# Decayed attention, a cosine network and slot experts on one core: the attention as twelve steps per quad, the high part of the gate on ScalarE

## What was changed

The constants LAG and RING keep their value of 2. The attention becomes twelve steps per quad and starts in slots -7 and 1, counted from the tile before its own; the first quads of tile 1 have a list of slots of their own. On TensorE `mlp_down` moves ahead of the attention and post. The cast to `g_hi` moves from VectorE to ScalarE and stands ahead of the next block's turns; the turns are written into `ang`, and GpSimd's low part moves to the top of the next slot. The diagonal is no longer summed from token rows: GpSimd multiplies r by k by channel, TensorE multiplies that with columns of u into PSUM, and one predicated copy writes all twelve blocks. The loads of r and k by token go. Several small VectorE instructions go or are merged, a state that starts anew is neither kept nor multiplied, and the softmax weights are divided once for seven tiles behind the loop. SyncE issues `load_quad` ahead of `move_y`. `r_end`, `ptot`, `wmax`, `flags` and `diag` get a buffer for each quad.

```diff
-QUAD_SLOT = [0, 6]
+QUAD_SLOT = [-7, 1]
+QUAD_STEPS = 12
+SECOND_SLOTS = [[-2, -2, -1, -1, 0, 1, 2, 3, 4, 5, 6, 7], [1, 5, 3, 4, 7, 8, 9, 10, 10, 11, 12, 13]]
-USES = ["flag", "kt0", "kt1", "a01h0", "a01h1", "a2h0", "a2h1", "yp0", "yp1"]
+USES = ["kt0", "kt1", "a01h0", "a01h1", "flag", "a2h0", "a2h1", "yp0", "yp1"]
-POST_SLOT = 4
+POST_SLOT = 2
+def slot_of(T, q, step):
+    return SECOND_SLOTS[q][step] if T == 1 else (T - 1) * SLOTS + QUAD_SLOT[q] + step
+def carries(T):
+    return T % 2 == 1
...
             def load_quad(T, q):
-                y_read(sp, T - 1, q)
+                wait(sp, a_done, T - 1, QUADS, q + 1)
...
             def load_tokens(T, q):
-                wait(sp, diag_done, T, QUADS, q)
-                sp.dma_start(r_tok[:, :, :, :], rtok_d[T, q]).then_inc(rk_in, 16)
-                sp.dma_start(k_tok[:, :, :, :], ktok_d[T, q]).then_inc(rk_in, 16)
+                y_made(sp, T - 1, q)
                 sp.dma_start(v_tok[q][:, :, :, :], vtok_d[T, q]).then_inc(v_in[q], 16)
...
                 for q in range(QUADS):
+                    load_quad(T + 1, q)
                     move_y(T, q)
-                    load_quad(T + 1, q)
                     load_tokens(T + 1, q)
...
             def diagonal(T, q, step):
-                if step == 0:
-                    wait(pool, rk_in, T - 1, 32 * QUADS, 32 * (q + 1))
-                    reading_product(T, q, r_tok, k_tok)
+                if step == 5:
+                    wait(pool, kr_in[q], T - 1, 32, 32)
+                    reading_product(T, q)
...
+            def reading_product(T, q):
+                wait(pool, diag_made, T, QUADS, q)
+                g.tensor_tensor(rk[:, :], rT[q][:, :], kT[q][:, :], ALU.mult).then_inc(rk_done, 1)
...
                 for slot in range(SLOTS):
+                    low(*((mid, slot - 1) if slot else (mid - 1, NF - 1)))
+                    for T, q, step in quads_at(mid, slot):
+                        diagonal(T, q, step)
...
             def first_tile():
                 act.wait_ge(consts, NCONST)
+                first_diagonal(0, (0, 1, 2))
                 first_keys(0)
-                first_diagonal(0, (0, 1))
                 first_keys(1)
-                first_diagonal(0, (2,))
                 first_states(0)
                 high_of_weights(0)
                 first_diagonal(1, (0, 1, 2))
...
                     wait(act, h_full, T, NF, f + 1)
-                    a.activation(turns[f % 2][:, :], hb[f % 2][:, 0:TT], ACT.Copy, scale=1.0 / PI2).then_inc(turns_done, 1)
+                    wait(act, glo_done, T, NF, f - 1)
+                    a.activation(ang[f % 2][:, :].bitcast(I32), hb[f % 2][:, 0:TT], ACT.Copy, scale=1.0 / PI2).then_inc(turns_done, 1)
+
+            def high(T, f):
+                wait(act, g_done, T, NF, f + 1)
+                wait(act, y_step, T, NF, f + 1 - RING)
+                a.copy(g_hi[(T * NF + f) % RING][:, :], ang[f % 2][:, :]).then_inc(ghi_done, 1)
...
+                    for T, q, step in quads_at(mid, slot):
+                        attention_out(T, q, step)
+                    if slot:
+                        high(mid, slot - 1)
+                    elif late is not None:
+                        high(late, NF - 1)
+                    mlp(mid, slot)
+                    if mid < NT - 1:
+                        x_out(mid + 1, slot)
+                    mlp_sine(mid, slot)
+                    for T, q, step in quads_at(mid, slot):
+                        attention(T, q, step)
...
+                if step == 7:
+                    j = use_of(q, "flag")
+                    bank = take(T, j)
+                    wait(pe, flag_done, T, QUADS, q + 1)
+                    t.matmul(bank[0:1, 0:FLAGS], ones[:, 0:1], flags[q][:, :], start=True, stop=True, skip_group_check=True)
+                    diagonal(T, q, bank, DIAG_AT).then_inc(ab_full[bank_of(j)], 1)
+                    pe.sem_inc(diag_made, 1)
...
+            def diagonal(T, q, bank, at):
+                wait(pe, rk_done, T, QUADS, q + 1)
+                if T == 0:
+                    pe.wait_ge(u_in, 32)
+                for c in range(CH):
+                    for pp in range(PAIRS):
+                        m = 2 * (c * PAIRS + pp)
+                        last = t.matmul(bank[:, at + m:at + m + 2], rk[:, pp * TT + c * P:pp * TT + (c + 1) * P], u_cols[:, q, pp, :],
+                                        start=True, stop=True, skip_group_check=True)
+                return last
...
-                for c, (side, col) in enumerate(KV_AT):
+                for c, (side, col) in enumerate(KV_AT[:CH - 1] if carries(T) else KV_AT):
...
-                    if mid is not None:
-                        mlp(mid, slot)
-                    if att is not None:
-                        for q in range(QUADS):
-                            attention(att, q, slot - QUAD_SLOT[q])
+                    mlp(mid, slot)
+                    mlp_down(mid, slot - LAG)
+                    for T, q, step in quads_at(mid, slot):
+                        attention(T, q, step)
                     if late is not None:
                         post(late, slot - POST_SLOT)
-                    if mid is not None:
-                        mlp_down(mid, slot - LAG)
...
-            pe.wait_ge(post_done, NT - 1)
+            pe.wait_ge(c_ready, 1)
...
             def scale(T, q, start):
...
+                v.scalar_tensor_tensor(sigma[q][:, :], ptot[q][:, :], P_LEAST, ptot[q][:, :], ALU.is_lt, ALU.max).then_inc(chain, nth(own))
                 chained()
+                v.reciprocal(start[:, ::P], sigma[q][:, :]).then_inc(chain, nth(own))
...
             def attention(T, q, step):
                 if step == 0:
+                    decays(T, q)
                 if step == 2:
+                    scale(T, q, seed)
+                    bounds(q)
+                if step == 3:
+                    prefix(T, q, seed)
+                if step == 4:
+                    reading(T, q)
+                if step == 9:
...
+            def attention_late(T, q, step):
+                if step == 7:
...
+                    v.copy_predicated(
+                        A[:, :, :, :, :].rearrange("p h c a n -> p h (c a) n"),
+                        ident[:, :].bitcast(I32).rearrange("p (a b n) -> p a b n", a=1, b=1).broadcast_to([P, 2, CHUNKS, P]),
+                        ab[b][:, DIAG_AT:DIAG_AT + 2 * CHUNKS].rearrange("p (m h a) -> p h m a", h=2, a=1).broadcast_to([P, 2, CHUNKS, P]))\
...
                 for slot in range(SLOTS):
+                    for T, q, step in quads_at(mid, slot):
+                        settle(T, q, step)
+                    angle(mid, slot)
+                    if mid < NT - 1:
+                        x_low(mid + 1, slot)
+                    for T, q, step in quads_at(mid, slot):
+                        attention(T, q, step)
+                    gate(mid, slot)
+                    for T, q, step in quads_at(mid, slot):
+                        attention_late(T, q, step)
...
             first_tile()
+            for slot in range(FIRST_SLOT, 0):
+                for T, q, step in quads_at(0, slot):
+                    attention(T, q, step)
...
+            dve.wait_ge(exp_done, 3 * (NT - 1))
+            divide(slice(0, (NT - 1) * CH), c_early, c_ready)
```

499 lines of the change are left out of this document (225 added, 274 removed).

## What the kernel has to compute

```python
state = 0                                   # 48 x 48 for each batch and head
for t in range(768):
    y[t] = r[t] @ (state + outer(u * k[t], v[t]))
    state = w[t][:, None] * state + outer(k[t], v[t])
h = x @ w_in                                # x: y as (3072, 384), w_in: (384, 2048)
x = (h * cos(h)) @ w_out                    # w_out: (2048, 384)
logits = x @ phi                            # phi: (384, 32)
slots = softmax(logits, over rows).T @ x    # 32 slots
out = softmax(logits, over slots) @ experts(slots)   # relu(s @ w1[e]) @ w2[e]
```

## Baseline

| | us |
|---|---|
| median of 3 runs | 706.64 |
| lowest, highest | 704.84, 707.95 |
| the profiled execution's own time | 708.85 |
| its span, first to last instruction | 707.1 |

### Profiler output for the unedited kernel

One profiled execution on the slowest core, in us unless ns is written; L12 is line 12 of the kernel. 1 busy time (PEld: TensorE's weight loads), 2 busy tenths in 40 slices (PEclk: granted clock), 3 DMA queues, 4 the chain that ended last, 5 costly groups with the idle time before them and its releaser, 6 DMA issues.

```text
span 707.1 us, 12771 instructions
## 1 busy us (share of the span) xinstructions
PE 602.1 (85%) x4719; PEld 532.1 (75%) x4719; DVE 501.3 (71%) x1262; ACT 325.4 (46%) x712; POOL 224.8 (32%) x195
## 2 busy tenths in 40 slices
PE   1637878979998999899988999799989999997894
PEld 1526767969887888788877889698878889986263
DVE  8837897497949895889579876978497955443223
ACT  1545533534563546454644464345634465563112
POOL 3243553334224331433243423342143312222000
PEclk9967999999999999999999999999999999999798
DMA  9963013310421041214031133104310007986248
GB/s 318 326 194 117 9 43 115 108 51 7 153 100 57 2 157 32 80 47 135 24 106 51 37 122 107 51 9 149 108 50 2 18 18 274 390 320 209 68 169 268
DMA packets 47463, 81.39 MB, mean 115 GB/s; under 512 B 4256, under 2 KB 29984, under 8 KB 47392
## 3 DMA queue, kind: packets, MB, share of 16 engines
q1 hardware_dynamic: 47392, 80.48, 33.8%
HBM read 71.02 MB, written 4.72 MB: 107 GB/s over the span
## 4 chain that ended last, share of the span: by engine, by line
PE 57%; DVE 24%; ACT 8%; issue 5%; DMA 3%; SPq 1%; DVEq 0%; POOL 0%; ACTq 0%; POOLq 0%
PE yb L1020 20%; PE hb L1005 18%; DVE zs L1243 4%; PE ab L855 3%; DVE ang L1476 3%; PE ab L880 3%; PE ab L874 3%; DVE r_end L1279 2%; DVE ang L1484 2%; DVE A L1319 2%; DMA over_att<-w_dram 2%; PE ab L893 1%; DVE tmp L1260 1%; ACT turns L716 1%; ACT L740 1%
## 5 line engine op out<-in xcount | busy, mean ns | idle before, releaser
L595 POOL TENSOR_TENSOR g_lo<-ang,g_hi 128x384 fp32r<-128x384 f32 x128 | 132.1, 1032 | 387.6 <-DVE g_hi L1489 387.6
L1005 PE MATMUL hb<-x_hi,win 128*128 128x384 f32 x768 | 220.9, 342 | 34.6 <-DVE ang L1484 22.1
L1020 PE MATMUL yb<-wout,g_hi 128*128 128x384 f32 x768 | 207.4, 351 | 1.2 <-POOL g_lo L595 1.2
L1005 PEld LDWEIGHTS hb<-x_hi,win 128*128 128x128 f32 x768 | 142.6, 190 | 43.1 <-DVE ang L1484 27.9
L722 ACT ACTIVATE ang<-ang 128x384 f32<-128x384 f32 x128 | 67.2, 525 | 171.0 <-DVE ang L1476 170.9
L1020 PEld LDWEIGHTS yb<-wout,g_hi 128*128 128x128 f32 x768 | 134.7, 190 | 12.6 <-issue 7.2
L1020 PE MATMUL yb<-wout,g_lo 128*128 128x384 f32 x384 | 130.1, 339 | 0.0
L1005 PE MATMUL hb<-x_lo,win 128*128 128x384 f32 x384 | 129.7, 338 | 0.0
L716 ACT ACTIVATE turns<-hb 128x384 int32<-128x384 f32 x128 | 62.8, 491 | 116.0 <-PE hb L1005 115.9
L1476 DVE SCALAR_TENSOR_TENSOR ang<-turns,hb 128x384 f32<-128x384 int32 x128 | 70.6, 552 | 62.7 <-ACT turns L716 62.3
L1484 DVE SCALAR_TENSOR_TENSOR ang<-ang,hb 128x384 f32<-128x384 f32 x128 | 70.0, 547 | 46.6 <-ACT ang L724 46.6
(11 more groups left out here) (248 smaller groups left out, 720.9 us busy)
## 6 DMA issues: line engine op xcount, KB each, us to landing
over_att<-w_dram SPq DMA_DIRECT2D x8, 1536.0 KB, 12.7
zs<-zs_dram SPq DMA_DIRECT2D x16, 384.0 KB, 3.6
zp<-zp_dram SPq DMA_DIRECT2D x16, 384.0 KB, 3.9
kT<-k_by_channel_dram SPq DMA_DIRECT2D x16, 384.0 KB, 5.0
rT<-r_by_channel_dram SPq DMA_DIRECT2D x16, 384.0 KB, 6.1
over_win<-w_dram SPq DMA_DIRECT2D x4, 1536.0 KB, 12.4
over_wout<-w_dram SPq DMA_DIRECT2D x4, 1536.0 KB, 8.3
r_tok<-r_by_token_dram SPq DMA_DIRECT2D x16, 288.0 KB, 5.6
```

The lines of the kernel that those rows point to most:

```text
L595: g.tensor_tensor(g_lo[f % RING][:, :], ang[f % 2][:, :], g_hi[f % RING][:, :].bitcast(F32), ALU.subtract).then_inc(glo_done, 1)
L1005: last = t.matmul(hb[f % 2][:, 0:TT], win[:, f, w, k, :], x[:, k, :], start=(n == 0), stop=(n == 3 * DK - 1))
L1020: last = t.matmul(yb[c][:, 0:DM], gx[f % RING][:, c * P:(c + 1) * P], wout[:, f, w, :], start=(f == 0 and n == 0), stop=(f == NF - 1 and n ...
```

## Measured

The kernel now needs 4.8% less time.

| | us |
|---|---|
| before, median of 4 runs beside it | 707.05 |
| after, median of 4 runs (672.03 to 674.59) | 672.74 |
| ratio of after to before | 0.9523, interval 0.9494 to 0.9553 |
| the profiled execution's own time, its span | 674.59, 672.9 |

The change makes the kernel faster by 34 us, 4.8%; the forecast was 671.0. The total came out nearly as forecast, its parts did not. The windows of after, cut as the earlier trace rows are: the start, tiles 0, 2, 6 and 7, and the end. The columns are those of the earlier trace rows.

What follows compares the result with a forecast made beforehand. TensorE bounds the middle tiles. Savings of 18.8 (tiles 1 to 5), 5.5 (tile 6), 6 (tile 0) and 7 (start), less 1.5 (end), make 35.8 us: 673 profiled, 671 off the median; own range 660 to 684, full 655 to 693.

Steps and rivals of the forecast that it cites:

- What bounds the loop: Middle tiles: TensorE is the bound, with 6.25 us idle in a 75.06 us period; the change brings 71.3.
- the down product ahead: TensorE in the loop: mlp_down's 1.6 us of work ahead covers four small waits, saving 3.4 us a tile.
- the gate's waits: TensorE's up product waiting for VectorE's gate: no more than 1 us of waits left per tile.
- TensorE's net additional work: Loop: the diagonal adds 2.3 us a tile, removed matmuls save 0.8, net +1.5; floor 70.3.
- nothing is left but TensorE's work: Rival, chance 0.15: diagonal at its lower bound, no wait stays; period 69, total 653, or 660 with only some of this.
- The predicated copy: VectorE, one copy of 1536 elements a quad: 1.9 us each, 3.8 a tile.
- The ring: ScalarE-VectorE chain from turns to cast: 3.25 us a slot; 68 us a tile with other work, under TensorE's 70.3.
- The slower rival: Rival, chance 0.07: ScalarE's cast ties turns to the gate, VectorE's other work adds; period 77, total 720.
- Tile 6: Saves 5.5 us: the loop's 3.75 plus 1.75 for attention steps that move to tile 0.
- Tile 0: Takes 75.5 us, 6 less, with more TensorE work and some 3 us of idle kept.
- The start: Before the first up product: 7 us less (4 + 3), between 3 and 11; VectorE's wait covers tile 1's first steps.
- The end: Tile 7 and tail: +0.7 for the ring, +0.5 for divisions, +1.5 us together with the wait's lower clock.

Runs made afterwards that it cites:

- before_down_first: The kernel before, with only the down product moved ahead of attention and post on TensorE: 699.09 us, ratio 0.9892.
- down_last: The kernel after, with the down product put back behind attention and post on TensorE: 686.36 us, ratio 0.9709.
- vector_load: The kernel after, with a useless 1024-element sum on VectorE in every slot of tiles 1 to 6, behind the gate: 680.18 us, ratio 0.9629.
- apart: The kernel after, with steps 6 and 7 of tile 1's second quad a slot earlier, so steps 7 and 8 no longer share one: 669.44 us, ratio 0.9471.
- diagonal_twice: The kernel after, with each diagonal matmul issued twice from the second tile's attention on: 708.44 us, ratio 1.0026.
- start_both: The kernel after, with y's second move ahead of the next quad's loads and GpSimd's two first weight products on VectorE: 672.55 us, ratio 0.9507.
- start_order: The kernel after, with y's second move ahead of the loads and GpSimd's two first weight products delayed into tile 0's slots: 671.66 us, ratio 0.9505.

## Review

### Why the prediction was right, and where it was not

**What bounds the loop** was read rightly: TensorE, with some 6 us of idle. Its removal was undersized. I forecast a period of 71.3 and got 69.47. Of the four terms: the down product ahead was 3.4 and gave 1.4 (`before_down_first`, `down_last`), since post's chains move with it; the gate's waits, of which I had left 1 us, went altogether; VectorE's lesser work brought 1.2, as far as it was tested, and 3.0 came with VectorE as busy as before (`vector_load`), which leaves the order of the steps; and TensorE's net additional work was 1.5 in the forecast, while its busy time rose by 0.6 (68.8 to 69.4), although the diagonal cost 2.7 and not 2.3. What of the rest was removed work and what the tails of fewer waits that the earlier trace rows count as busy was not separated. The rival "nothing is left but TensorE's work" had this period (69) right, but from the diagonal's lower bound, wrongly: the diagonal lay above even the 0.095 that I took as the upper one. That bound came from a wrong division, by six where there are five distances; read rightly, at 0.11, it gives 2.6 us a tile against the 2.7 measured.

**VectorE.** The predicated copy (1.9 forecast, 1.89) was right. I had left out the smaller sums and flags, which are about half of the step from 50 to 42 us. The other half is the same work in less time, which the prediction had nowhere: the twelve scans went from 6.2 to 4.0 us, the two long scans from 4.4 to 3.5, the two products by r from 2.5 to 2.0.

**The ring** was right to 0.03 us. One block's chain in tile 7, from ScalarE's timeline, as in the earlier trace rows:

```profile
602.21 0.51 ACT L755 CAST g_hi<-ang 128x384 fp32r<-128x384 f32 x1 [0.62 <-DVE ang L1532]
...
605.43 0.51 ACT L755 CAST g_hi<-ang 128x384 fp32r<-128x384 f32 x1 [0.62 <-DVE ang L1532]
```

Cast to cast is 3.22 us; 3.25 was forecast. The slower rival, the ring with VectorE's work in the open, decided from a period of 76.2; even with 17 us more of work on VectorE, behind the gate, the period is 70.7.

**Tile 6**, 5.5 forecast (3.75 + 1.75), gave 7.1: the loop's gain of 5.6, undersized as above, and 1.5 for the steps that it no longer has.

**Tile 0** was 6 us forecast and gave 1.6. Failed: "keeps some 3 us of idle". It has 5.5, 3.0 of which are the two steps in one slot, and a clock of 0.90 over 80.1 us costs 8 us, where 0.94 over 81.7 cost 4.9. The list of slots stood in the diff; I charged it nothing. `apart` gives 75.0, against the 75.5 that the prediction had.

**The start** was 7 us forecast (3 to 11) and gave 1.1, outside the range. Failed: that the first steps of tile 1 are covered, "where VectorE waits anyway for the move". The cover was real (12.11 us of VectorE's idle ahead of `x_lo` before), but I priced these steps by their own durations and not beside GpSimd's weight products, and they filled it. The waiting for the move itself fell by 2.3 us (`x_hi` at 52.11, before 54.40), where I took 3, in spite of the loads ahead of it.

**The end** was 1.5 us longer by forecast and came out 3.5 longer. The four divisions last 2.85 us, not 2.1, and the lower clock behind the wait had too little in the sum.

The total was right because two sizes erred against each other: the loop and tile 6 gave 35 where 24.3 stood in the sum, while the start, tile 0 and the end gave -0.8 where 11.5 stood. That is luck for the point; the range would have held with either error alone (660 and 683).

### What to carry to other kernels

Where one engine is the bound and another feeds it, look at the feeding engine's order before taking work off it: here 17 us more work on VectorE, behind the gate, cost 1.2 us a tile, and 3.0 us of gain stayed with its busy time as it was before. A wait is covered by work moved ahead of it only if what starts the awaited chain stays where it was. A serial chain of small instructions at the end of a pipeline belongs into the gaps of its last turns. Two dependent steps belong in different slots: pauses of TensorE of 3.0 and 5.2 us were paid a second time in clock here, one of 1.4 us was not. And where an experiment moves an instruction between two others, look in the trace whether both are there in every slot.

### What the runs showed of the hardware

- TensorE's clock fell to 1.2 GHz with the engine busy without a gap: 24 records of two moving columns in one stretch (2.70 us) were followed by 3.4 us at that level in 11 of 12 cases in `diagonal_twice`; the 12 rows of 12 records (1.36 us) in tiles 1 to 6 of after were not (1.00 in each tile).
- In a row of fp32 records with a stationary operand of 128x128, the starts are 0.113 us apart with two moving columns (`diagonal_twice`, after) and 0.11 with 128 (before).
- VectorE's scans were held by GpSimd's products: six take 2.00 us undisturbed (`start_both`, `start_order`) and 8.10 at the start of after; two take 5.61 in tile 0 of `start_order`.
- A copy under a predicate takes 0.44 us for 256 elements, 0.73 for 512 and 1.89 for 1536, the last with a doubly broadcast source (after).
